# Two expert layers behind an attention: routing of the next layer's rows moved ahead of the second product

### What is the reference?

```python
# channel attention over (2, 5056, 256), then two expert layers on its 10112 rows
def moe(x, gate_in, w1, w2):              # E = 8 experts, D = 256, F = 1024
    logits = ...                          # layer one: cosine to expert_emb / tau; layer two: x @ w_gate
    e = argmax(logits, axis=1)
    gate = softmax(logits)[e]             # layer two: also * sigmoid(x @ w_output_gate)[e]
    for each expert i:
        rows = (e == i)
        h = maximum(x[rows] @ w1[i], 0)
        out[rows] = gate[rows] * (h @ w2[i])
    return out

out = moe2(moe1(attention(q, k, v)))      # float32 throughout
```

### Which lines change?

VectorE runs the four parts of `y_route_1` behind chunks 1 to 4 of the first product, not from chunk 5 on. The rank product goes ahead of the second product. ScalarE's exponentials for the routing go behind its chunk 6. TensorE's last tile of an expert is a second copy of the body, with `transpose_w2` between the two halves of its second product; the copies of the transposed w2 go further ahead on ScalarE and VectorE. The layer's last dispatch has an output buffer and an index tile of its own (`y_last`, which is `x_in_even`, and `y_pos_last`). SyncE loads the first tail rows' registers ahead of its waits for the scatters, and ScalarE writes the last pad regions behind `take_tail_xT(L, 1)`.

```diff
+        y_last = x_in_even
+        y_pos_last = sb("y_pos_last", [P, SUB], I32)
...
-        def each_tile(eng, m, before_expert, body, tile, big, next_weights=None):
+        def each_tile(eng, m, before_expert, body, tile, big, next_weights=None, last_body=None):
...
-                        with eng.Fori(0, full) as t:
+                        with eng.Fori(0, full - 1 if last_body else full) as t:
                             body(eng.snap(tile), eng.snap(big), pair, par, t, start)
                             eng.reg_add(tile, tile, 1)
                             eng.reg_add(big, big, 1)
+                        if last_body:
+                            last_body(eng.snap(tile), eng.snap(big), pair, par, pairs)
+                            eng.reg_add(tile, tile, 1)
+                            eng.reg_add(big, big, 1)
...
+                first_rows = tail_rows(1)
                 if m == 0:
                     for g in range(NG):
                         sp.wait_ge(scattered[g], 16 * G * B)
...
-                    for i in range(SUB):
-                        e = SUB * (n - 1) + i
-                        row = sp.value_load(plan[m][0:1, TAIL_ROW, e:e + 1], min_val=e * CAP, max_val=e * CAP + TOK)
+                    for i, row in enumerate(first_rows if n == 1 else tail_rows(n)):
...
-            def dispatch(n):
+            def dispatch(n, y_out=y_out, y_pos_i=y_pos_i):
                 L = layers[0]
                 hold(pool, L.y_ready, n)
-                if not isinstance(n, int) or n > 1:
+                if y_out is not y_last and (not isinstance(n, int) or n > 1):
                     hold(pool, L.y_scattered, (n - 1) * (16 * SUB))
...
-            dispatch(pool.snap(tile))
+            dispatch(pool.snap(tile), y_last, y_pos_last)
...
-                for n in range(TP):
+                for n in range(2):
                     pad_region(act, m, SUB * n + 1, padded[n])
                 take_tail_xT(L, 1)
+                for n in range(2, TP):
+                    pad_region(act, m, SUB * n + 1, padded[n])
...
                         split_w1_hi(L, pair + par, 1 - par)
+                        if m == 0:
+                            copy_w2T(2 * pair + (par + 2))
                         split_w2_hi(L, pair + par, 1 - par)
                         if m == 0:
-                            copy_w2T(2 * pair + (par + 2))
...
                         nc.scalar.activation(h_hi[:, c, :], h_ps(c, SUB * P), ACT.Relu).then_inc(h_hi_ready[c], 1)
+                        if m == 0 and c == 6:
+                            y_exps(n)
                     take_xT(L, n + 1)
-                    if m == 0:
-                        y_exps(n)
...
                     def before_y():
+                        if m == 0:
+                            copy_w2T(2 * pair + (par + 2))
                         split_w1_lo(L, pair * 2 + (par + 1), 1 - par)
                         split_w2_lo(L, pair * 2 + (par + 1), 1 - par, range(DPIECES))
-                        if m == 0:
-                            copy_w2T(2 * pair + (par + 2))
...
-                        if m == 0 and c >= FC - lead:
-                            y_route_1(n, c - (FC - lead), y_lg)
-                    if m == 0:
-                        for part in range(lead, 4):
-                            y_route_1(n, part, y_lg)
+                        if m == 0 and 1 <= c <= 4:
+                            y_route_1(n, c - 1, y_lg)
...
                     transpose_x(L, n + 1)
+                    if m == 0:
+                        y_rank(n)
                     pe.wait_ge(L.y_ready, n)
...
-                            if m == 0 and s * FC + c == 8:
-                                y_rank(n)
                         if s == SUB - 1:
                             last.then_inc(L.tile_done, 1)
+                        elif between:
+                            between()
+
+                def last_body(n, big, pair, par, pairs):
+                    def do():
+                        transpose_w2(1 - par, 2 * pair + (par + 2), pair + (par + 1))
+
+                    body(n, big, pair, par, None, None, lambda: unless_last(pe, pair, par, pairs, do))
 
                 def behind(pair, par, pairs):
                     def do():
-                        if m == 0:
-                            transpose_w2(1 - par, 2 * pair + (par + 2), pair + (par + 1))
-                            multiply_w2g(4 * (2 * pair + (par + 2)))
+                        multiply_w2g(4 * (2 * pair + (par + 2)))
```

More of the change, by code:

```diff
@@ L496, in _, with tail_rows @@
                     pad_region(sp, m, SUB * n, padded[n])
+                def tail_rows(n):
+                    return [sp.value_load(plan[m][0:1, TAIL_ROW, e:e + 1], min_val=e * CAP, max_val=e * CAP + TOK)
+                            for e in range(SUB * (n - 1), SUB * n)]
+                first_rows = tail_rows(1)
                 if m == 0:
@@ L1246, in y_route_1, with y_route_2 @@
                     V.tensor_tensor(y_seen[:, 2, :], y_seen[:, 1, :], y_hot[:, 1, :], op=ALU.add).then_inc(y_hot_ready, 1)
-            def y_route_2(n):
+            def y_route_2(n, y_pos_i=y_pos_i):
                 def wait(i):
@@ L1325, in body @@
                 def body(n, big, pair, par, t, start):
-                    lead = FC - 5
                     with dve.If(t > 0):
@@ L1351, in _ @@
                         y_route_1(n_end, c, y_lg)
-                    y_route_2(n_end)
+                    y_route_2(n_end, y_pos_last)
                     make_plan(1)
@@ L1579, in before_expert, with body @@
                     hold(pe, L.w1_split, pair * 2 + (par + 2))
-                def body(n, big, pair, par, t, start):
+                def body(n, big, pair, par, t, start, between=None):
                     pe.wait_ge(L.xT_ready, n + 1)
@@ L1600, in body @@
                                                 start=(c == 0 and at == 0), stop=(c == FC - 1 and at == len(PARTS) - 1))
-                            if m == 0 and s * FC + c == 8:
-                                y_rank(n)
                         if s == SUB - 1:
                             last.then_inc(L.tile_done, 1)
+                        elif between:
[4 more added lines that the diff above has]
+                    body(n, big, pair, par, None, None, lambda: unless_last(pe, pair, par, pairs, do))
                 def behind(pair, par, pairs):
                     def do():
-                        if m == 0:
-                            transpose_w2(1 - par, 2 * pair + (par + 2), pair + (par + 1))
-                            multiply_w2g(4 * (2 * pair + (par + 2)))
+                        multiply_w2g(4 * (2 * pair + (par + 2)))
                     unless_last(pe, pair, par, pairs, do)
-                each_tile(pe, m, before_expert, body, tile, big, (None, behind))
+                if m == 0:
+                    each_tile(pe, m, before_expert, body, tile, big, (None, behind), last_body)
+                else:
+                    each_tile(pe, m, before_expert, body, tile, big)
                 if m == 0:
```

### Where does the old version spend its time?

How to read it: one execution, slowest core, us unless ns; L and a number is a source line. 1 busy time by engine, 2 the same in 40 slices (tenths; PEclk the granted TensorE clock), 3 DMA queues, 4 the chain that set the end, 5 groups by cost and what they waited for, 6 DMA issues and landing times.

```text
span 1330.6 us, 27740 instructions
## 1 busy us (share of the span) xinstructions
PE 1233.4 (93%) x9754; PEld 1205.6 (91%) x9755; DVE 730.2 (55%) x2535; ACT 480.3 (36%) x1138; POOL 327.3 (25%) x461
## 2 busy tenths in 40 slices
PE   7997852999999999999999967999999999999995
PEld 6886752999999999999999966999999999999995
DVE  5678871246666666666666661344444454444454
ACT  6566861232332332333233222332233342233342
POOL 1004774112222122122212221222222222222222
PEclk9999985989999999899999987999999999999998
DMA  8756645833411111011111128611111131111121
GB/s 311 282 189 227 217 168 205 290 123 120 145 49 45 43 42 49 25 40 49 43 38 49 46 97 289 217 48 40 48 48 43 44 102 47 48 48 40 47 97 37
DMA packets 75223, 137.58 MB, mean 103 GB/s; under 512 B 8836, under 2 KB 54799, under 8 KB 74160
## 3 DMA queue, kind: packets, MB, share of 16 engines
q1 hardware_dynamic: 47776, 82.19, 18.8%
q0 software_dynamic: 12288, 31.74, 6.6%
q10 hardware_dynamic: 15120, 23.16, 5.1%
HBM read 101.02 MB, written 38.57 MB: 105 GB/s over the span
## 4 chain that ended last, share of the span: by engine, by line
PE 80%; DMA 1%; issue 1%; POOL 1%; DVE 1%; SPq 0%; POOLq 0%; ACT 0%; DVEq 0%
PE ps L1599 34%; PE ps L1588 34%; PE ps L1526 4%; PE ps L1535 3%; PE ps L1473 3%; POOL dispatched L631 1%; PE ps L1511 1%; DMA dispatched<-y_out,y_pos_i 1%; PE ps L1487 0%; DMA x_in<-dispatched 0%; PE ps L1480 0%; PE ps L1540 0%; DMA dispatched<-arena,pos_i 0%; SPq L510 0%; DVE w_lo L1039 0%
## 5 line engine op out<-in xcount | busy, mean ns | idle before, releaser
L905 ACT ACTIVATE h_hi<-ps 128x256 fp32r<-128x256 f32 x624 | 239.8, 384 | 596.8 <-PE ps L1588 596.8
L1599 PE MATMUL ps<-w_hi,h_hi 128*128 128x272 f32 (+1 forms) x1248 | 364.8, 292 | 0.0
L1599 PE MATMUL ps<-w_hi,h_lo 128*128 128x272 f32 (+1 forms) x1248 | 356.2, 285 | 0.0
L1599 PE MATMUL ps<-w_lo,h_hi 128*128 128x272 f32 (+1 forms) x1248 | 354.9, 284 | 0.0
L1588 PE MATMUL ps<-xT_hi,w_hi 128*128 128x256 f32 x1248 | 353.9, 284 | 0.6 <-issue 0.4
L1588 PE MATMUL ps<-xT_lo,w_hi 128*128 128x256 f32 x1248 | 353.2, 283 | 0.0
L1588 PE MATMUL ps<-xT_hi,w_lo 128*128 128x256 f32 x1248 | 353.1, 283 | 0.0
L1331 DVE SCALAR_TENSOR_TENSOR h_lo<-ps,h_hi 128x256 fp32r<-128x256 f32 x624 | 263.9, 424 | 141.6 <-ACT h_hi L905 128.5
L1588 PEld LDWEIGHTS ps<-xT_hi,w_hi 128*128 128x128 f32 x1248 | 237.3, 190 | 1.1 <-issue 0.6
L1588 PEld LDWEIGHTS ps<-xT_lo,w_hi 128*128 128x128 f32 x1248 | 237.0, 190 | 0.0
L1588 PEld LDWEIGHTS ps<-xT_hi,w_lo 128*128 128x128 f32 x1248 | 236.9, 190 | 0.0
(11 more groups left out here) (236 smaller groups left out, 1529.0 us busy)
## 6 DMA issues: line engine op xcount, KB each, us to landing
x_in<-dispatched SPq DMA_DIRECT2D x80, 264.0 KB, 2.7
raw<-in_moe_w_dram ACTq DMA_DIRECT2D x14, 1024.0 KB, 7.9
arena<-in_moe_w_dram SPq DMA_DIRECT2D x12, 1024.0 KB, 9.7
arena<-in_q_dram SPq DMA_DIRECT2D x13, 640.0 KB, 5.0
arena<-in_k_dram SPq DMA_DIRECT2D x13, 640.0 KB, 6.8
raw<-in_moe_w_dram SPq DMA_DIRECT2D x6, 1024.0 KB, 7.7
v_sb<-in_moe_w_dram SPq DMA_DIRECT2D x6, 1024.0 KB, 5.5
v_sb<-in_v_dram SPq DMA_DIRECT2D x4, 1280.0 KB, 7.3
```

The lines of the kernel that those rows point to most:

```text
L905: nc.scalar.activation(h_hi[:, c, :], h_ps(c, SUB * P), ACT.Relu).then_inc(h_hi_ready[c], 1)
L1599: last = T.matmul(big_y_ps(s, width), h_halves[h][:, c, s * P:(s + 1) * P], w2_halves[w][:, par, c, 0:width], start=(c == 0 and at == 0), ...
```

### How long did it take before?

| what | value |
|---|---|
| median of the timed runs | 1332.51 us |
| profiled execution: its time / its span | 1332.48 us / 1330.6 us |
| TensorE matmuls busy, share of the span | 1233.4 us, 93% |
| VectorE / ScalarE / GpSimd busy | 55% / 36% / 25% |
| a steady first product (L1588 x48) | 5.70 us |
| first use of the gate product (L1511 x32), at 285.62 | 3.48 us |
| TensorE's waits from 330 us on: for rows of layer two (x_in) | 16.1 us, once |
| for the copy of the transposed w2 ahead of L1511 | 1.6 us, once |
| for y_hot ahead of the rank product (L1493) | 2.9 us, once |

### What was predicted before the run?

TensorE was taken to bound the part the change touches, so only its idle stretches could be won. 5.5 + 2.6 + 1.2 + 0.8 = 10.1 us, less 0.6, gave 1323.0 us; range 1319.5 to 1328 us.

### Faster or slower?

Change in run time: -0.79%.

The changed kernel takes 1322.46 us, the median of four runs (1321.49 to 1323.16), against 1333.16 us for four runs of the kernel before (1332.16 to 1333.93). The ratio is 0.9921 with a 95% interval of 0.9905 to 0.9936: faster by 0.8%, small but clear of the spread of the runs. The profiled execution took 1321.77 us with a span of 1319.9 us.

A forecast was written before the change was run, and what follows sets the result against it.

The forecast's parts named there:

- change of experts: Between layer one's experts: the 1.6 us wait goes, gate product 6.02 to 3.48, half the first product's 2.5; about 5.5 us.
- start of layer one: Where layer one begins: the tail rows' register loads leave the path, about 0.8 us won.
- steady tiles: In layer one's tiles of 12.33 us TensorE hardly waits, so nothing should be won, but something can be lost.
- half of the slow first product: First product behind the gate product, 8.23 instead of 5.70 us: half of 2.5 counted, since a low clock may still follow.
- end of layer one: Last dispatch no longer waits for the previous scatter, 2.6 us; first tail rows' register loads leave the chain, 1.2 us.
- 0.6 us off its sum: Taken off the summed gains for the second copy of the tile's code and ScalarE's later pad writes.
- The strongest way to slower: In 39 tiles: routing ends 0.8 us later than laid out, TensorE waits 0.4 us each, 15.6 us, time 1338.6 us.
- about 0.4 us of slack: In a steady tile: one-hots ready near 435.7, TensorE ends the transposes near 436.2, so the rank product need not wait.

### Why was the prediction right?

**Main cause.** The kernel is 10.7 us faster because stretches in which TensorE stood idle or ran on a slow clock shrank, not because it has less work. The largest part, 5.06 us, lies at the one change of experts in layer one, where the 16 transposes of the next w2 now run inside the last tile and their copies no longer keep TensorE waiting. Another 4.30 us lie at the passage from layer one to layer two (an output buffer of its own for the last scatter, and register loads ahead of the wait for it), and 1.13 at the start of layer one (again the loads), of which 0.7 went back in the tail tiles behind it. The steady tiles gave another 0.7, and 0.2 lie in stages that no edit touches.

The forecast was 9.5 us below a kernel of 1332.51 us, so 1323.0; measured were 10.7 below 1333.16, so 1322.46. The two totals lie closer than the two gains, because the kernel before was 0.65 us longer beside the changed one.

**The change of experts: forecast 5.5, measured 5.06.** The prediction said that the wait for the copies of the transposed w2 (1.6 us) would vanish, that the gate product would be back at full clock (6.02 to 3.48 us) and that half of the slow first product behind it would be won; the three terms add up to 5.4. The traces gave 1.6, 2.54 and 0.91. With the transposes put back behind the tile, and nothing else changed, the gap of 1.6 us returned and the stretch grew by 3.46 us; the reordered copies alone did not close it. The half was a guess that came out near by luck. The granted clock shows what was left. These rows give a stretch, TensorE's and the other engines' busy time in it, then PEclk, DMA share and GB/s. The kernel before (gap, gate product, first product):

```profile
543.00:544.60 1.60, 0.07 (x1) 0.00 (x0) 1.60 (x5) 1.09 (x2) 1.11 (x1) 1.00 0.14 50
544.66:550.60 5.94, 5.93 (x33) 5.94 (x33) 2.36 (x4) 0.00 (x0) 0.72 (x1) 0.59 0.06 23
...
552.00:556.00 4.00, 4.00 (x21) 4.00 (x21) 1.35 (x4) 1.15 (x3) 0.00 (x0) 0.51 0.02 4
```

The changed kernel (gate product, first product):

```profile
541.99:545.40 3.41, 3.41 (x34) 3.41 (x32) 3.41 (x8) 0.27 (x1) 0.15 (x1) 0.99 0.00 0
545.47:546.80 1.33, 1.33 (x8) 1.33 (x8) 0.84 (x3) 0.28 (x1) 1.10 (x1) 0.50 0.00 0
...
548.20:551.00 2.80, 2.80 (x24) 2.80 (x23) 1.74 (x9) 1.47 (x4) 0.00 (x0) 0.90 0.00 0
```

In the kernel before, the clock was granted at half (1.2 of 2.4 GHz) from within the gate product, some 1 us behind its start, to about 556 us; in the changed kernel, from the end of the gate product to about 548.8. After the change TensorE had no gap there, only the gate product, whose matmuls move 16 columns where those of the two large products move 256 and 272, and the clock fell all the same. It does not always: with the routing put back late and the rank product left early, the same gate product ran with no gap right ahead of it and at full clock, and the first product behind it took 5.80 us. What decides this was not found.

How much of it an execution pays differs with the same code. With the transposes between the halves, and no gap, the stretch took 24.84 to 24.89 us in four executions and 26.44 in a fifth; with the gap it took 29.93 in one and 28.33 in another. In both with the gap the clock fell within the first 2.1 us of the gate product, and in none of those without it ahead of 2.9 us. So the part of the 5.06 us that is sure is the gap of 1.6; the clock added 0.3 to 3.5, by which execution with the gap is set against which without. The Trainium skill, "TensorE: Matmul & The Clock Gate", section "Part 1: The HAM clock gate", says that the count of slow matmuls at a kernel's start is run-variable for one and the same kernel; the spread of 1.6 us here, in the middle of a kernel, is of that kind.

**The end of layer one: forecast 2.6 + 1.2, measured 2.72 + 1.58.** The prediction laid out the last tile's chain without the wait for the scatter ahead of it, and had the positions ready at 792.4 instead of 795.0, 17.2 us behind the last tile's start; they were ready 17.04 behind it. The loads of the tail rows' registers left the path. With the last dispatch alone put back into the common buffer the positions came 1.77 us later; with the routing alone put back, 0.41 later, nearly all of it in one VectorE operation that the edit does not touch; with both put back, 2.81 later, the state of before. So with the early routing in place the buffer is worth 1.8 us, and the early routing alone, without the buffer, 1.0. The prediction gave the whole 2.6 to the buffer and did not see that the early routing also hastens the scatter that was waited for. With the register loads put back behind the waits this passage grew by 1.07 us, and 0.5 of the 1.58 are left. The traces place them: the first of the two loads took 0.54 us in the kernel before and 0.27 with the loads put back, and the rows took 2.42 us to land and not 2.20. Whether ScalarE's later pad writes did this, or the execution, is not shown: the pad writes were not put back alone.

**The start of layer one: forecast 0.8, measured 1.13, of which 0.7 did not last.** With the loads put back it grew by 1.19 us, so the loads are all of it. The tail tiles and the first product behind the start took 0.71 us longer after the change. They begin on a slow clock: the first 16 matmuls of the tail product took 3.13 us after and 2.64 before, and the first big product 7.96 and 7.75. The tail product began 1.4 us earlier, at 225.32 and not at 226.73, but the granted clock rose from half at about 227.9 and not 228.3, only 0.4 us earlier. The loads put back showed the same in reverse: these stretches took 0.8 us less than in the three executions with an equally long attention stage and the loads ahead. So the net gain at the start is 0.3 to 0.4 us. The prediction took 0.6 us off its sum for the second copy of the tile's code and for the later pad writes; no stretch shows a loss from either, and it made up for this loss by luck.

**The steady tiles: forecast none, measured 0.73.** This step was missed, though it is small. A tile takes 12.315 us with the rank product ahead of the second product, and 12.333 with it in the middle; 39 tiles make that 0.7 us. With the routing and the rank product put back, the two long stretches of tiles returned to 228.64 and 216.31 us. The rank product's two matmuls take some 0.05 us of the chain in the middle of the second product and 0.03 behind the transposes. Why they are cheaper there was not tested.

**The danger did not come true, and it was real.** The strongest way to slower was that TensorE waits for the routing in every tile; the prediction gave about 0.4 us of slack, 0.5 by its own two times (435.7 and 436.2). The trace shows 0.6 (one-hots at 520.93, rank product at 521.57) and no wait. With the rank product left early and the routing's parts put back behind chunk 5, TensorE stood for 62.2 us in 39 waits, a tile took 14.11 us instead of 12.31, and the kernel took 1391.81 us. So the rank product may go early only with the routing early: together they are worth 0.7 us in the steady tiles, and the rank product alone costs 70.

### What carries over to other kernels?

Where one engine is busy 93% of the span, read its few gaps one by one and look for a slow-clock stretch behind each: at the change of experts, closing a gap of 1.6 us won up to 3.5 us of low clock with it, though another 1.6 us of low clock stayed without any gap. Where work begins on a slow clock, starting it earlier can win less than the time moved: 1.1 us ahead at the start of layer one left 0.4. Two edits at one wait need not be additive (here 1.8 and 0.4 us undone singly, 2.8 together), so price them on the chain and not by summing. Before a small product is moved ahead of a large one, compare the time at which its operand is ready with the time at which the engine arrives, in one tile of the timeline: 0.6 us of slack was enough, and a routing 1.6 us too late cost 70 us in 39 tiles.

### What did the runs show of the hardware that was not expected?

- The granted clock fell to half within or right behind a product of 3.5 us that had no gap before it but only 16-column matmuls. In one execution it fell inside that product, which then took 3.87 us, with 8.47 for the product behind it. In another it did not fall at all: 3.48 us at a granted clock of 1.00, and 5.80 for the product behind it.
- The attention stage, the same code in all kernels, took 3.7 to 4.8 us more in four of eight profiled executions; the granted clock from 120 to 140 us was 0.74 to 0.83 there against 0.94 to 0.95. The tail tiles and first product behind it took another 0.9 to 1.1 us (79.61 to 79.72 against 78.57 to 78.73, with the loads ahead in all). Together this moves a total by some 0.4%, more than the smaller edits here, which only the stretches of the traces resolve.
- The last dispatch of layer one is two scatters; the second lands 4.4 us behind its issue, 4.41 before and 4.40 after, and in the tile ahead of it 4.68 to 5.22. The Trainium skill, "DMA: Bandwidth & Descriptors", section "Anatomy of one DMA — SWDGE (gpsimd) path", gives about 2.0 us as the fixed cost of a transfer; for this scatter the trace shows more than twice that.
